# Attention, a softplus layer and eight gated experts: the order of VectorE's drains and of a few copies, splits and sums

## The edit

In `unit_rest`, each drain stands one place earlier in the list, the first at its head. ScalarE takes p5 of unit 8 and the high part of its h11 ahead of the split `tokens_b(4)`. VectorE takes the sum u2 and the result h11 of unit 9 between the low parts "22" and "12" of unit 8, and no longer takes that h11 at the start of the first expert. Two waits of VectorE on its own splits go with them.

```diff
@@ ScalarE, ahead of the first expert
             take_s1(4 * SL, 0)
             tokens_b(3)
+            take_p5(4 * SL, 0)
+            relu_hi(4 * SL, 0, "11")
             tokens_b(4)
-            take_p5(4 * SL, 0)
-            for quarter in QUARTER:
+            for quarter in ("22", "12", "21"):
                 relu_hi(4 * SL, 0, quarter)
@@ VectorE, unit_rest(V, v, drains)
-                for step in (("s", "22"), ("l", "11"), ("d",), ("s", "12"), ("l", "22"), ("d",), ("s", "21"), ("d",),
-                             ("l", "12"), ("l", "21"), ("d",), ("d",), ("d",), ("d",), ("d",)):
+                for step in (("d",), ("s", "22"), ("l", "11"), ("d",), ("s", "12"), ("l", "22"), ("d",), ("s", "21"),
+                             ("d",), ("l", "12"), ("l", "21"), ("d",), ("d",), ("d",), ("d",)):
@@ VectorE, ahead of the first expert
             relu_lo(4 * SL, 0, "22")
+            sum_u2(4 * SL + 1, 1)
+            dve.wait_ge(e_lo, 16 * SL + 1)
+            result_11(4 * SL + 1, 1)
             relu_lo(4 * SL, 0, "12")
-            sum_u2(4 * SL + 1, 1)
             relu_lo(4 * SL, 0, "21")
             tokens_b(1)
+            dve.wait_ge(e_lo, 16 * SL + 4)
@@ VectorE, expert
-                        result_11(V, v)
+                        if not (start and u == 0):
+                            result_11(V, v)
                         sum_u3(V, v)
```

## The computation

```python
def _moe_ref(x, w_in, w_out):            # first layer, softplus; x is the attention's output, 1152 x 512
    h = x @ w_in                         # 512 x 2048
    g = np.maximum(h, 0.0) + np.log1p(np.exp(-np.abs(h)))
    return (g @ w_out).astype(np.float32)

def _moe2_ref(x, w_gate, w1, w2):        # second layer, 8 experts of 512 x 1024 and 1024 x 512
    logits = x @ w_gate
    P = np.exp(logits - logits.max())
    for _ in range(8):
        P /= P.sum(1, keepdims=True) + 1e-09
        P /= P.sum(0, keepdims=True) + 1e-09
        P *= N / E
    for e in range(E):
        h = np.maximum(x @ w1[e], 0.0)
        out += P[:, e:e + 1] * (h @ w2[e])
    return out
```

## Where the time went without the edit

| what | value |
|---|---|
| median of 3 runs | 1108.05 us (1107.52 to 1108.26) |
| profiled execution, its own time | 1108.32 us, span 1106.4 us, granted clock 0.997 |
| busy: PE (TensorE), DVE (VectorE), POOL (GpSimd), ACT (ScalarE) | 98%, 73%, 47%, 45% |
| chain that ended last | PE 90%, POOL 3%, DVE 2%, ACT 2%, issue 1% |
| units of the first layer | about 235 to 337 us of the span |
| ScalarE's `tokens_b(4)` ahead of the copy of p5 of unit 8 | starts at 348.23 after 1.37 us without work, for GpSimd's sum of tokens |
| ScalarE's copy of p5 of unit 8 | starts at 348.87, 0.36 us |
| TensorE's P3 of unit 8 | starts at 349.38 after a wait of 1.02 us |

### Profiler output for the unedited kernel

The page is one execution under the profiler, slowest core; times in us unless marked ns, Lnnn a source line. Parts: engine busy times, 40 slices in busy tenths (PEclk is TensorE's granted clock), DMA queues, the critical chain, the costliest instruction groups (busy, mean ns, idle before and its releaser), DMA issues.

```text
span 1106.4 us, 19942 instructions
## 1 busy us (share of the span) xinstructions
PE 1089.6 (98%) x6752; PEld 991.5 (90%) x6752; DVE 805.4 (73%) x1402; ACT 496.1 (45%) x1127; POOL 516.6 (47%) x546
## 2 busy tenths in 40 slices
PE   7999999999998999999999999999999999999999
PEld 5888999999896889889899899999899899898997
DVE  6999775557679887776866768667676767768664
ACT  5888765667674323443323323333233333333231
POOL 6999682215258334352542625335343443524420
PEclk8999999999999999999999999999999999999999
DMA  4434001011111110110111011110110201102002
GB/s 116 107 92 107 23 1 58 1 61 54 39 39 39 39 58 20 59 51 26 58 37 57 20 56 57 38 57 19 57 57 24 71 19 57 57 19 59 18 2 85
DMA packets 67706, 52.94 MB, mean 48 GB/s; under 512 B 32576, under 2 KB 56384, under 8 KB 67648
## 3 DMA queue, kind: packets, MB, share of 16 engines
q1 hardware_dynamic: 66448, 51.93, 15.7%
q10 hardware_dynamic: 1200, 0.27, 0.1%
HBM read 49.83 MB, written 2.36 MB: 47 GB/s over the span
## 4 chain that ended last, share of the span: by engine, by line
PE 90%; POOL 3%; DVE 2%; ACT 2%; issue 1%; SPq 1%; DMA 0%; POOLq 0%; ACTq 0%; DVEq 0%
PE ps_y L1833 37%; PE ps_h L1833 29%; PE ps_g L1833 14%; PE ps_o L1833 4%; PE ps_p L1878 2%; PE ps_s L1852 2%; POOL w1c_l L764 1%; DVE zl L1274 1%; POOL w1c_l L781 1%; PE ps_s L1833 0%; ACT h_work L1080 0%; POOL h L771 0%; ACT h_work L1078 0%; ACT h_work L1082 0%; PE ps_t L1805 0%
## 5 line engine op out<-in xcount | busy, mean ns | idle before, releaser
L771 POOL TENSOR_TENSOR h<-u,p 128x256 f32<-128x256 f32 (+1 forms) x72 | 64.2, 891 | 442.5 <-DVE u L1475 441.4
L1498 DVE SCALAR_TENSOR_TENSOR zl<-h,zh 128x256 fp32r<-128x256 f32 (+1 forms) x256 | 204.9, 818 | 7.6 <-ACT zh L1063 7.6
L1833 PE MATMUL ps_y<-w2c_h,zh 128*128 128x512 f32 x512 | 199.8, 390 | 0.0
L1833 PE MATMUL ps_y<-w2c_l,zh 128*128 128x512 f32 x512 | 199.2, 389 | 0.0
L1833 PE MATMUL ps_y<-w2c_h,zl 128*128 128x512 f32 x512 | 198.9, 388 | 0.0
L1063 ACT ACTIVATE zh<-h 128x256 fp32r<-128x256 f32 (+1 forms) x256 | 106.9, 441 | 136.5 <-POOL h L771 58.1
L865 ACT ACTIVATE s<-ps_h 128x256 f32<-128x256 f32 (+1 forms) x72 | 29.5, 409 | 290.9 <-PE ps_h L1833 290.9
L764 POOL TENSOR_TENSOR w1c_l<-ws,w1c_h 128x1024 fp32r<-128x1024 f32 x36 | 105.3, 2924 | 53.3 <-ACT w1c_h L865 53.3
L1833 PEld LDWEIGHTS ps_y<-w2c_h,zl 128*128 128x128 f32 x512 | 96.1, 188 | 20.1
L1833 PEld LDWEIGHTS ps_y<-w2c_h,zh 128*128 128x128 f32 x512 | 96.2, 188 | 19.0
L1833 PEld LDWEIGHTS ps_y<-w2c_l,zh 128*128 128x128 f32 x512 | 96.2, 188 | 18.4
(11 more groups left out here) (330 smaller groups left out, 3047.2 us busy)
## 6 DMA issues: line engine op xcount, KB each, us to landing
rc<-in_moe_w_dram SPq DMA_DIRECT2D x64, 512.0 KB, 3.7
q_nat<-in_q_dram SPq DMA_DIRECT2D x16, 128.0 KB, 2.6
v_nat<-in_v_dram SPq DMA_DIRECT2D x16, 128.0 KB, 2.4
raw<-in_moe_w_in_dram SPq DMA_DIRECT2D x8, 256.0 KB, 3.2
raw<-in_moe_w_out_dram SPq DMA_DIRECT2D x8, 256.0 KB, 3.2
rc<-in_moe_w_in_dram SPq DMA_DIRECT2D x4, 512.0 KB, 5.8
rc<-in_moe_w_out_dram SPq DMA_DIRECT2D x4, 512.0 KB, 4.2
out_dram<-acc SPq DMA_DIRECT2D x8, 256.0 KB, 2.0
```

Of the source, the lines that this page charges most:

```text
L771: pool.tensor_tensor(h22[:, 0:n], u3[:, 0:n], p5[:, 0:n], ALU.add).then_inc(h22_done, 1)
L1498: dve.scalar_tensor_tensor(out=z_place(u, quarter, 1), in0=rows[:, 0:n], scalar=0.0, in1=z_place(u, quarter, 0).bitcast(F32), op0=ALU.max, ...
L1833: last = pe.matmul(dst, a[x], b[y], start=start and i == 0, stop=stop and i == 2)
```

## On the chip

Run time stayed within half a per cent, down by 0.32%.

The kernel went from 1108.07 us to 1104.27 us (medians of 8 runs each), a ratio of 0.9968 with a 95% interval from 0.9957 to 0.9979: 3.8 us less by the medians, 2.3 to 4.8 us by that interval. The profiled execution after took 1103.84 us, with a span of 1101.4 us at a granted clock of 0.998.

What follows compares the result with a forecast made beforehand. TensorE, busy 98% of the span and 90% of the chain that ended last, was taken to set the end. Gains 1.4 + 1.0 + 1.5 less 0.2 made 3.7 us, from 1108.05 to about 1104.3 us; range 1103.2 to 1106.2 us.

Steps and rivals of the forecast that it cites:

- A wait of TensorE that goes is a gain to the end: Whole kernel: TensorE sets the end, so the change can bring little more than the waits it acts on, 4.2 us.
- The drain at V = 4: Unit V = 4: drained in VectorE's idle time, the bank is free before TensorE asks, and its 1.4 us wait goes.
- The copy of p5 ahead of the split that waits for GpSimd: ScalarE's copy of p5: the waiting split of tokens no longer stands ahead of it, so 1.0 us is gone.
- The sum u2 between the splits: Unit 9: u2 behind one split instead of two comes about 1.7 us earlier; 1.5 of 1.8 us taken.
- h11 ahead of the last two splits: Unit 9: output products wait for the last two splits, now behind h11, so u2 counts 1.5 of 1.8 us.
- The drain at the head of V = 2 and V = 6: V = 2 and 6: 0.40 us idle, later sums about 1 us back, ScalarE's copies follow; 0.2 us charged.
- The feared other side: Late sums hold p5 back in both units, h11 the last splits, 1.5 to 2 us each: 1109.5 us; slower: 0.04.

## Review

### Why the prediction was right in its total and off in some of its terms

The time fell because TensorE, which sets the end, waits less for VectorE and ScalarE to free its banks. Between 258 us and 370 us of the span its waits were 1.4 us for a drain, 0.4 us (two times) for drains of V = 7, 1.0 us for ScalarE's copy of p5 and 1.8 us for VectorE's sum u2, together 4.6 us; after the change they are 0.4 us, 1.0 us and 0.2 us, 1.6 us. The start of one matmul in the first expert against one in the plain half of the first layer moved up by 3.63 us, and the measured time fell by 3.8 us, from 1108.07 to 1104.27. The forecast was 1104.3 us.

- *A wait of TensorE that goes is a gain to the end.* Right. From the first expert on, the lead that TensorE had won stayed the same; no wait shows there, before or after.
- *The drain at V = 4 (VectorE adding output products from a bank to their sum) gives 1.4 us.* Right. VectorE did it at 284.10 instead of 286.81, in time in which it had been idle, and TensorE's lead grew by 1.6 us there. With all drains put back the wait was 1.5 us again.
- *The copy of p5 ahead of the split that waits for GpSimd gives 1.0 us.* Right in kind, somewhat small: TensorE's lead grew by 1.2 us. With the copy alone put back, TensorE waited 1.4 us for it and the kernel took 1106.13 us. This wait is longer than the 1.0 us of before because TensorE came there 2.2 us earlier than in the kernel before, and the copy only 1.8 us.
- *The sum u2 between the splits gives 1.5 of its 1.8 us.* Right: the wait fell to 0.2 us. With u2 and h11 both put back it was 1.9 us, and the kernel took 1107.07 us.
- *h11 ahead of the last two splits costs a few tenths, as the output products wait for these.* Wrong, and the sign too. No wait for them shows. With h11 alone put back, the last two splits ended at 353.21 us, with it early at 353.17. But TensorE waited 1.1 us for h11, which has to be read from its bank before the product P4 may overwrite it, and the kernel took 1106.22 us (0.998 of the kernel before, measured beside it, against 0.9968 for the change). By the starts of the same matmul, and the clock aside, the early u2 alone won only 0.4 us of the 1.7 us that both won: most of the wait passed to the next bank. The prediction looked at what the moved work delays and not at who waits for the work itself.
- *The drain at the head of V = 2 and V = 6 costs 0.2 us in all.* The mechanism was right, the size far too small. VectorE had 0.40 us of idle time there, now waits 0.49 us for TensorE's first piece, and drains for 0.69 us; its later sums come 0.7 us late (the prediction said about 1 us), and ScalarE's last high part waits 1.35 us where it waited 0.66. The prediction followed this as far as ScalarE's copies. The delay went on: ScalarE's high parts of the next weights, GpSimd's low parts of these (4.6 us of work ahead of its result h22), the abs, exp and log of the next unit. TensorE met its end as a wait of 0.4 us for s1 behind V = 2, where it lost 0.6 us of its lead, and in a wait of 1.0 us for a low part behind V = 6, where it lost 0.8 us. With the old order in V = 2 and 6 alone, the first wait was gone, the second 0.6 us, TensorE 1.36 us further ahead, and the kernel took 1103.45 us (ratio to the kernel before 0.9957, 0.994 to 0.9974, against 0.9968, 0.9957 to 0.9979, for the change). The 0.6 us that stayed of the second wait are no delay: ScalarE's first work on h22 of V = 7 and TensorE both were 2.0 us earlier there than in the kernel before, and TensorE then won 0.9 us more where the drains of V = 7 no longer held it. So the delay of V = 6 cost 0.7 us: 0.4 us of that wait, and 0.3 us less won at the drains of V = 7.
- *What the sum left out.* The new order also took away the waits for drains of V = 7. Without the delay of V = 6, this gave TensorE 0.9 us, of which 0.5 us went again in the wait for the low part. And a wait costs some 0.2 us more than the number beside it: the wait of 1.80 us for u2 stood between matmuls that started at 354.47 and 356.55, 2.08 us apart instead of 0.12. This is why the leads won are a little larger than the waits that went.

So the total came out by luck, as errors met: 1.1 us too little was charged for V = 2 and 6 (0.6 + 0.7 - 0.2), and 1.0 us or so was missing among the gains (0.5 us in V = 7, 0.2 us each for the drain of V = 4 and for p5, 0.1 us for u2): 3.7 - 1.1 + 1.0 = 3.6 us. The feared other side, 1.5 to 2 us lost in each of V = 2 and 6 because p5 comes late, and as much again by the early h11, was not reached: 0.6 us, 0.7 us and nothing, and no wait for p5 shows in either unit.

### What to carry to other kernels

When an engine in lockstep with the bottleneck has its list reordered, look at each place apart: the same rotation gave TensorE 1.6 us in the unit where VectorE had 1.32 us of idle time to fill, and cost it 0.6 and 0.7 us in the two units where it had 0.40 us. Follow a delay through all engines up to the next thing that TensorE needs, not only to the first engine that catches it. And when a work item is moved up to free one bank, move up as well what frees the next bank, or the wait only changes its name (1.9 us for u2 became 1.1 us for h11).

### What the runs showed of the hardware that was not expected

**Which instructions of VectorE GpSimd holds up.** After the change, GpSimd ran two sums of tokens in a row:

```profile
348.29 2.55 POOL L738 TENSOR_TENSOR xbs<-acc,xbs 128x640 f32<-128x640 f32 x1
350.80 1.75 POOL L739 TENSOR_TENSOR xbs<-acc 128x640 f32<-128x640 f32 x1
```

VectorE's split, which reads both inputs from SBUF, began at 349.33 and took 1.79 us, to 0.3 us behind the end of the first of these. Such a split that began at 346.62, with GpSimd idle until 346.85, took 0.41 us. The sum u2 and the result h11, which read one input from a PSUM bank, took 0.41 and 0.42 us in the middle of the second. So what the new order puts between the splits is just what GpSimd does not hold up. The Trainium skill, page "SBUF — State Buffer", section "Who interferes with whom", says that an instruction of VectorE with two inputs in SBUF contends with a GpSimd instruction that reads SBUF, while one with at most one such input, outside the two-port modes, does not. These lines agree.

**A wait can be followed by a lower clock.** With u2 and h11 late, the granted clock was 0.77 in the 4 us that hold the end of the wait of 1.90 us, and 0.80 in the next 4 us. Matmuls of 256 columns started 0.21 us apart, the lower level (1.2 GHz), from 354.2 us to 357.4 us, which cost 1.5 us beside the 1.67 us of the wait. In the profile of the kernel before, a wait of 1.80 us at the same place was followed by starts 0.12 us apart and a granted clock of 1.00. The 10 times of the kernel with both late fall into two groups, 1106.36 to 1106.78 us and 1107.35 to 1108.35 us, and the slowest two have the lowest granted clock over the whole span, 0.995 against 0.997. That the clock makes the difference between the groups is likely but not shown, nor that the wait brings it about: the trace is of one execution alone. The Trainium skill, page "TensorE: Matmul & The Clock Gate", section "Wait — 56ns, not 53.3ns?", gives starts N / 1.2 GHz apart at the lower level and N / 2.4 GHz plus 2.5 ns at the upper, an estimate of 0.213 us and 0.109 us for 256 columns. The first agrees with the trace, and at the upper level the trace shows 0.12 us.
